# Attention and two MLPs in split fp32r: score and PV matmuls at widths of 64, 128 and 192 in place of 256

### What does this kernel compute?

```python
def _attn_ref(q, k, v):                       # (4, 8, 576, 64)
    scores = scale * np.matmul(q, k.transpose(0, 1, 3, 2))
    mask = pos[:, None] // 64 >= pos[None, :] // 64
    scores = np.where(mask, scores, -1000000000.0)
    scores = scores - np.max(scores, axis=-1, keepdims=True)
    attn = np.exp(scores)
    attn = attn / (np.sum(attn, axis=-1, keepdims=True) + 1e-09)
    return np.matmul(attn, v).astype(np.float32)
```

### Which lines change?

Score matmuls of blocks 0, 1 and 2 stream 64, 128 and 192 keys. PV of the early queries streams, for its second key tile, the two blocks that see it (128 columns); PV of the late queries streams three blocks (192) for the fourth key tile and one (64) for the fifth. The zeros that padded these are no longer written.

```diff
                     if b < NB - 1:
-                        parts = [(S_AT[b], 0, max(SPLIT_Q, keys(b)))]
+                        parts = [(S_AT[b], 0, keys(b))]
...
-                outputs(n, h, O_EARLY + h * SPLIT_Q, [(EARLY, 0, 4), (EARLY + 4, 0, 4)])
+                outputs(n, h, O_EARLY + h * SPLIT_Q, [(EARLY, 0, 4), (EARLY + 6, 2, 2)])
...
-                outputs(n, h, O_LATE[h], [(0, 0, 5), (5, 0, 5), (10, 0, 5), (16, 1, 4), (21, 1, 4)])
+                outputs(n, h, O_LATE[h], [(0, 0, 5), (5, 0, 5), (10, 0, 5), (17, 2, 3), (24, 4, 1)])
...
                 dve.memset(probs[b][:, keys(b):keys(b) + BLOCK], 0.0)
-            for t in (pt_hi, pt_lo):
-                for first, end in ((16, 17), (21, 24), (EARLY + 4, EARLY + 6)):
-                    dve.memset(t[:, first:end, :].bitcast(FP32), 0.0)
             dve.drain().then_inc(pads_zeroed, 1)
```

### What does the profiler show before the change?

One profiled execution on the slowest core, in us unless ns is written; L12 is line 12 of the kernel. 1 busy time (PEld: TensorE's weight loads), 2 busy tenths in 40 slices (PEclk: granted clock), 3 DMA queues, 4 the chain that ended last, 5 costly groups with the idle time before them and its releaser, 6 DMA issues.

```text
span 1076.4 us, 15842 instructions
## 1 busy us (share of the span) xinstructions
PE 1057.8 (98%) x6098; PEld 1006.2 (93%) x6098; DVE 463.3 (43%) x924; ACT 409.4 (38%) x969; POOL 213.9 (20%) x219
## 2 busy tenths in 40 slices
PE   7999999899999999999999999999999999999998
PEld 7999999899999999999999999798999999899997
DVE  6888988542232232232322322633334333333332
ACT  5999999743121221221211224523222222222221
POOL 3476777854000000000000023620000000000000
PEclk8999999999999999999999999999999999999999
DMA  4566556244000000000000022400000000000000
GB/s 98 127 151 148 140 143 158 60 132 115 1 1 1 1 1 1 2 1 1 1 1 1 1 60 59 137 30 30 1 1 30 1 29 0 0 29 0 30 1 30
DMA packets 76163, 47.15 MB, mean 44 GB/s; under 512 B 60992, under 2 KB 60992, under 8 KB 76096
## 3 DMA queue, kind: packets, MB, share of 16 engines
q1 hardware_dynamic: 76096, 46.23, 16.3%
HBM read 36.70 MB, written 4.79 MB: 39 GB/s over the span
## 4 chain that ended last, share of the span: by engine, by line
PE 92%; POOL 2%; ACT 2%; DVE 1%; DMA 1%; issue 1%; SPq 1%; ACTq 0%; POOLq 0%; DVEq 0%
PE ps_h L710 28%; PE ps_y L786 18%; PE ps_h L802 18%; PE ps_y L733 14%; PE ps_o L652 5%; PE ps_w L641 3%; PE ps_s L628 2%; PE ps_s L630 2%; PE ps_s L629 2%; PE ps_w L587 1%; DMA rcp_cols<-rcp_rows 1%; POOL o_sum L545 1%; POOL Wv L503 0%; PE ps_o L740 0%; POOL v_both L521 0%
## 5 line engine op out<-in xcount | busy, mean ns | idle before, releaser
L786 PE MATMUL ps_y<-Wo,Wg 128*128 128x512 f32 x648 | 161.6, 394 | 2.4 <-DVE Wg L1163 2.4
L1146 DVE TENSOR_TENSOR act_t<-ps_h,act_t 128x384 f32<-128x384 f32 x72 | 40.1, 557 | 261.9 <-ACT act_t L952 261.9
L997 ACT ACTIVATE act_t<-ps_h 128x384 f32<-128x384 f32 x96 | 47.2, 492 | 274.9 <-PE ps_h L802 272.3
L710 PE MATMUL ps_h<-x_hi,Wg 128*128 128x384 f32 x576 | 147.3, 336 | 1.8 <-issue 1.0
L802 PE MATMUL ps_h<-x_hi,Wv 128*128 128x384 f32 x576 | 147.3, 336 | 0.0
L733 PE MATMUL ps_y<-u_hi,Wo 128*128 128x384 f32 x576 | 146.2, 334 | 0.7 <-issue 0.7
L710 PE MATMUL ps_h<-x_hi,Wv 128*128 128x384 f32 x576 | 146.1, 334 | 0.0
L786 PEld LDWEIGHTS ps_y<-Wo,Wg 128*128 128x128 f32 x648 | 120.3, 188 | 25.6 <-DVE Wg L1163 3.7
L1178 DVE TENSOR_SCALAR act_t<-act_t 128x384 f32<-128x384 f32 x96 | 37.4, 390 | 243.4 <-ACT act_t L997 243.4
L952 ACT ACTIVATE act_t<-ps_h 128x384 f32<-128x384 f32 x72 | 35.4, 492 | 249.1 <-PE ps_h L710 249.1
L802 PEld LDWEIGHTS ps_h<-x_hi,Wv 128*128 128x128 f32 x576 | 105.8, 188 | 6.1
(11 more groups left out here) (94 smaller groups left out, 1831.6 us busy)
## 6 DMA issues: line engine op xcount, KB each, us to landing
raw<-in_moe_w_out SPq DMA_DIRECT2D x28, 256.0 KB, 2.7
o_sum<-o_both SPq DMA_DIRECT2D x32, 144.0 KB, 2.3
rcp_cols<-rcp_rows SPq DMA_DIRECT2D x32, 144.0 KB, 3.3
q_nat<-in_q SPq DMA_DIRECT2D x32, 128.0 KB, 2.4
k_nat<-in_k SPq DMA_DIRECT2D x32, 128.0 KB, 2.4
v_nat<-in_v SPq DMA_DIRECT2D x32, 128.0 KB, 3.2
raw<-in_moe_w_in SPq DMA_DIRECT2D x16, 256.0 KB, 3.1
out<-y_sb SPq DMA_DIRECT2D x5, 768.0 KB, 3.6
```

What stands on the lines that cost most here:

```text
L710: last = pe.matmul(dst[:, 0:CH], in_cols(slots, part, kt, f), x, start=(kt == 0 and i == 0), stop=(kt == KD - 1 and i == 2))
L786: last = pe.matmul(ps_y[:, t * BANK:(t + 1) * BANK], g[f % NG][:, toks], w[part], start=(f == 0 and i == 0), stop=(f == NF2 - 1 and i == 2))
L997: act.activation(act_t[f % 2][:, :], ps_h[f % NG][:, 0:CH], ACT.Exp).then_inc(e_done, 1)
L1146: dve.tensor_tensor(a, g[:, 0:CH], a, ALU.mult).then_inc(gs_done, 1)
```

### How fast was the old version?

| what | value |
|---|---|
| time, median of 3 runs | 1076.62 us (1076.32 to 1077.76) |
| the profiled execution: time | 1078.22 us |
| the profiled execution: span | 1076.4 us |
| PE, PEld busy | 1057.8 us (98%), 1006.2 us (93%) |
| VectorE, ScalarE, GpSimd busy | 463.3 us, 409.4 us, 213.9 us |
| granted TensorE clock, mean | 0.995 |

### What happened to the run time?

Change in run time: -0.25%.

The changed kernel takes 1073.92 us (median of 18 runs, 1073.15 to 1075.98) where the kernel before takes 1076.89 us in its own 18 runs: 2.97 us less, a ratio of 0.9975 with a 95% interval of 0.9969 to 0.9982. That is a small gain, clear of the noise. The forecast was 1112 us.

The account below looks back on a forecast made before the run. The prediction took TensorE to bound attention. It added 37 us over 16 pairs for four-pass narrow matmuls, less about 1 us of memsets and pipeline slack, giving 1112 us, range 1072 to 1120 us.

Parts of the forecast that it names:

- TensorE sets the pace of attention: Attention stage: TensorE is busy all 30.00 us of a 30 us stretch, ScalarE 28.89 and VectorE 26.88.
- time taken from it shows only in part: Attention stage: time taken from TensorE's stream shows only until ScalarE's few per cent of slack are used up.
- narrow fp32r matmuls would be handled as full fp32, in four passes over their columns: Scores and PV: fp32r products below 256 columns take four passes, 2.33 us more per pair of heads.
- the 37 us: Scores and PV: time added over 16 pairs by four passes in the narrowed matmuls, 2.33 us per pair.
- each narrow matmul would be held by a floor of 0.11 us: Scores and PV: 336 one-pass narrow matmuls save 0.01 us each, 3.4 us, ending at 1073 us.
- the strongest way to the other side: Scores and PV: one pass, only the 0.11 us floor holds, 1073 us; faster by over 0.2% had chance 0.22.
- the memsets and some slack would give about 1 us: Memsets removed at the start, with pipeline slack: about 1 us less.

### Why was the prediction wrong, point by point?

The main cause of what was measured: in a stream of matmuls that each load a stationary factor of 128 columns, one follows another every 0.11 us at best, since the load of the next takes as long as that, and 256 streamed columns took only 0.12 us. Narrowing 21 matmuls of a pair of heads to 64, 128 or 192 columns therefore took on average 9 ns from each, 0.19 us from a pair (12.05 to 11.86 us), about 3 us over 16 pairs; the kernel went from 1076.89 to 1073.92 us.

- **That TensorE sets the pace of attention, and that time taken from it shows only in part** was right. It was busy 30.00 of 30 us before and after. In the two traced executions about 1 us of the saving returned as waits for ScalarE, itself held in part by the fold on GpSimd; the medians still differ by 2.97 us.
- **That narrow fp32r matmuls would be handled as full fp32, in four passes over their columns**, was the step that failed, and with it the 37 us and the time of 1112 us. It was an assumption with no row behind it. In the changed kernel the third product of a score block (high part of k, low part of q) lasts 276 ns at 128 and at 192 columns, less than the 282 ns at 256, and matmuls of 128 columns start 0.11 us apart, where four passes would have asked for 0.22 us. The Trainium skill (FP8 and Floating Point Precision, TensorE Precision Notes) states four passes for true FP32. The step that no run bore out was to carry that over to narrow fp32r. A row of the kernel before already spoke against it: the transposes have fp32 operands and 128 columns and yet started 0.11 us apart, although a transpose need not stand for a product.
- **That each narrow matmul would be held by a floor of 0.11 us**, read from the transposes, which stream half as many columns and start 0.11 us apart against 0.12 us, was right. It gave 336 x 0.01 us = 3.4 us and a time of 1073 us, and was put down as the strongest way to the other side; a gain of over 0.2% had a chance of 0.22. That rival is what happened. The closeness of the number is in part luck, as 0.01 us is the difference of two figures rounded to 0.01 us. With all 21 matmuls cut to 64 columns the kernel took 1074.90 us, a ratio of 0.9972 against 0.9975, so between these widths columns are worth nothing that the runs can tell.
- **What the floor is** had been left open. Halving the stationary columns of the same 21 matmuls, with the streamed ones as they were and the PV tiles in another order, brought starts 0.05 to 0.06 us apart and the ratio to 0.9942 (0.9922 to 0.9962), from four runs; the same halving and order at 256 streamed columns left starts 0.11 to 0.12 us apart and gave 0.9987 (0.9978 to 0.9997). Halving the stationary columns also halves the rows of the output. But with all of them at 64 streamed columns, a narrow matmul with 128 stationary columns took only 0.03 us right behind one of 320, and 0.11 us behind another narrow one, so the floor is not in the matmul's own work. It is the loading of the stationary factor, which runs beside the stream of the matmul before it. The Trainium skill (TensorE: Matmul & The Clock Gate, LDWEIGHTS) puts loading at the number of stationary columns divided by 1.2 in ns, which is by estimate 107 ns for 128 and 53 ns for 64; the starts 0.11 and 0.05 to 0.06 us apart agree.
- **That the memsets and some slack would give about 1 us** did not show: with the memsets put back the changed kernel took 1074.51 us, a ratio of 0.9972 (0.9962 to 0.9981), no different from the change.

The better reading was in the rows. The transposes had shown what a 128-wide matmul costs when it loads 128 stationary columns as the products do, and the four-pass story outweighed it on no evidence from this kernel. The range of 1072 to 1120 us held the result only because it reached down to the rival.

Not settled: how much of the gain is lost to the waits for GpSimd in a typical execution, as only one of each was traced, and whether the scores and PV give 9 and 12 parts of it. Neither part was run alone. Nor was the new order of the PV tiles.

### What carries over to other kernels?

Before cutting streamed columns, compare the distance between matmul starts at the present width with that of the narrowest kind in the trace that loads as many stationary columns. Here the narrow one was nearly as far apart (0.11 against 0.12 us), and the stationary loading was the floor. What took the floor down was fewer stationary columns in several neighbours in a row; fewer matmuls were not tried. With 128 stationary fp32r columns the two costs met near 256 streamed ones. Padding a narrow matmul up to that width cost 9 ns each on average, and so did very little harm.

### What did the runs show of the hardware?

The cost of a matmul in a stream was the longer of two things: its own columns (0.12 us for 256), and the loading of the stationary factor of the next (0.11 us for 128 columns, 0.05 to 0.06 us for 64). Widths of 64 to 192 in fp32r ran with no penalty of their own: 64 columns behind a 320-wide matmul took 0.03 us. And a shortened matmul saves only if the next one loads little. With the loading halved in 21 matmuls a pair, the pair fell from 11.86 to 11.63 us, not by the 0.87 us counted. About 0.28 us of the difference (an estimate) is full loads behind each run; most of the rest is waits of TensorE (0.31 us in one pair), some of them for ScalarE (5.1 us in 22 waits, where there had been 0.6 us in one).
